# The channel MLP of an attention-mixer-MoE kernel: plain float32 products in place of three on split operands

### Which function is being tuned?

```python
# attention: B=4, H=8, S=576, D=64; the result is x of shape (4, 576, 512)
def _moe_ref(x, w_tok1, w_tok2, w_ch1, w_ch2):
    xt = x.transpose(0, 2, 1)
    h = np.maximum(xt @ w_tok1, 0.0) @ w_tok2
    u = x + h.transpose(0, 2, 1)                     # (4, 576, 512)
    h2 = np.maximum(u @ w_ch1, 0.0) @ w_ch2          # 512 -> 1536 -> 512
    return (u + h2).astype(np.float32)

def reference(...):
    x = _attn_ref(q, k, v)          # pooled attention + local attention, heads side by side
    x = _moe_ref(x, ...)            # token MLP, then channel MLP
    return _moe2_ref(x, ...)        # 4 causal attention experts, top 2 mixed by a gate
```

### What does the change do?

The channel MLP's weights and activations are no longer split. `wc1` and `wc2` land as float32 and are used so; `ch1` and `ch2` make one float32 matmul a product, on `U` itself and on `h2`, the float32 ReLU output that ScalarE writes. The heads and remainders of `wc1`, `wc2`, `u` and `h` go, with their semaphores. `wc2` now lies beside `wc1`; the expert weights get room of their own and land during the third chunk, and the experts' activations lie where `wc1` and `wc2` were.

```diff
@@ units_order / mlp_order
-        if n == UNITS:
-            steps.append(("split_u", 0))
...
-        if z + 1 < NCHUNK:
-            steps.append(("split_u", z + 1))
-        else:
+        if z == 2:
             steps += [("proj_weight", k) for k in range(MT)]
             steps += [("out_weight", k) for k in range(2)]
+        if z + 1 == NCHUNK:
             steps += [("split_x", 0, k) for k in range(MT)]
...
-        (wc1h, wc1l), at_free = place(
-            at_w1, ("wc1h", [P, MT, CH], F32R), ("wc1l", [P, MT, CH], F32R))
+        (wc1, wc2), at_free = place(
+            at_w1, ("wc1", [P, MT, CH], F32), ("wc2", [P, CT, DM], F32))
...
+        (h2,), end2 = place(at_h, ("h2", [P, CT, CHUNK], F32))
...
@@ sync
                 elif kind == "proj_weight":
...
-                        sp.wait_ge(ch1_done, CT * NCHUNK)
+                        sp.wait_ge(second_done, 2 * MT * B)
@@ tensor: ch1
-                if z == m == 0:
-                    pe.wait_ge(wc1_lo, NWC1)
+                if m == 0 and (z == 0 or batch_of(z) != batch_of(z - 1)):
+                    pe.wait_ge(*drained["second", batch_of(z), 2 * MT - 1])
                 for k in range(MT):
-                    if m == 0:
-                        pe.wait_ge(ul_done, MT * z + k + 1)
-                    w = slice(m * P, (m + 1) * P)
-                    done = three(psum[:, t, 0:CHUNK], wc1h[:, k, w], wc1l[:, k, w],
-                                 uch[:, k, :], ucl[:, k, :], k == 0, k == MT - 1)
+                    if z == m == 0:
+                        for c in range(3):
+                            pe.wait_ge(s_wc1[3 * k + c], 16)
+                    done = mm(psum[:, t, 0:CHUNK], wc1[:, k, m * P:(m + 1) * P], U[:, k, chunk(z)],
+                              k == 0, k == MT - 1)
@@ tensor: ch2
-                    w = slice(d * P, (d + 1) * P)
-                    done = three(psum[:, t, 0:CHUNK], wc2h[:, k, w], wc2l[:, k, w],
-                                 hh[:, k, :], hl[:, k, :], k == 0, k == CT - 1)
+                    done = mm(psum[:, t, 0:CHUNK], wc2[:, k, d * P:(d + 1) * P], h2[:, k, :],
+                              k == 0, k == CT - 1)
@@ scalar
-            def wc1_weight(i):
-                _, hi, landed, _ = wc1_piece(i)
-                act.wait_ge(s_wc1[i], 16)
-                copy(hi, landed).then_inc(wc1_hi, 1)
...
-                act.activation(hh[:, m, :], psum[:, bank["ch1", z, m], 0:CHUNK],
-                               ACT.Relu).then_inc(hh_done, 1)
+                act.activation(h2[:, m, :], psum[:, bank["ch1", z, m], 0:CHUNK], ACT.Relu
+                               ).then_inc(drained["ch1", z, m][0], 1)
@@ vector
-            def ch1(z, m):
-                dve.wait_ge(hh_done, CT * z + m + 1)
-                relu_rest(hl[:, m, :], psum[:, bank["ch1", z, m], 0:CHUNK], hh[:, m, :]
-                          ).then_inc(drained["ch1", z, m][0], 1)
```

More of the change, by code:

```diff
@@ L328, in bass_attention_mixer_moe @@
         (uh, ul), at_h = place(at_free, ("uh", [P, MT, S], F32R), ("ul", [P, MT, S], F32R))
[L329 to L339, removed]
+        (h2,), end2 = place(at_h, ("h2", [P, CT, CHUNK], F32))
+        (wph, wpl, woh, wol, ot, p_e, outs, pTh, pTl), end3 = place(
+            end2, ("wph", [P, MT, PROJ], F32R), ("wpl", [P, MT, PROJ], F32R),
             ("woh", [P, 2, DM], F32R), ("wol", [P, 2, DM], F32R),
             ("ot", [P, S], F32), ("p_e", [P, 4, S], F32),
[L342 to L345, removed]
+            ("outs", [P, 2, DM], F32),
+            ("pTh", [P, 2, PT_COLS], F32R), ("pTl", [P, 2, PT_COLS], F32R))
+        (oh, ol), end_o = place(at_h, ("oh", [P, 4, S], F32R), ("ol", [P, 4, S], F32R))
+        assert end_o <= end2
+        (qh, ql, kh, kl, vph, vpl, scT, nmx, sums, lg, cmp_, cmp2, rank, gw, gmax, scl, scw, tri,
+         tri2), end4 = place(
+            at_w1,
             ("qh", [P, 2, S], F32R), ("ql", [P, 2, S], F32R),
@@ L348, in bass_attention_mixer_moe @@
             ("vph", [P, ST, NE, P], F32R), ("vpl", [P, ST, NE, P], F32R),
[L349 to L352, removed]
+            ("scT", [P, S], F32),
             ("nmx", [P, 4], F32), ("sums", [P, 2, ST, 2], F32), ("lg", [P, ST, NE], F32),
@@ L357, in bass_attention_mixer_moe @@
             ("tri", [P, NE, NE], F32), ("tri2", [P, NE, NE], F32))
-        assert max(end, end2, end4) <= nc.sbuf_usable_end
+        assert end4 <= at_free and max(end, end3) <= nc.sbuf_usable_end
         raw = {name: nc.alloc_sbuf_tensor_at(name + "_raw", shape, F32, offset=raw_at[name])
                for name, shape in (("wt1l", [P, ST, TOK]), ("wt2l", [P, KT, S]),
-                                   ("wc1l", [P, MT, CH]), ("wc2l", [P, CT, DM]),
-                                   ("wpl", [P, MT, PROJ]), ("wol", [P, 2, DM]))}
+                                       ("wpl", [P, MT, PROJ]), ("wol", [P, 2, DM]))}
         psum = ctx.enter_context(nc.psum_tensor("psum", [P, 8, 512], F32))
@@ L392, in bass_attention_mixer_moe @@
         first_done, h1h_done, second_done = sem("first_done"), sem("h1h_done"), sem("second_done")
-        tok_hi, tok_lo, wc1_hi, wc1_lo = sem("tok_hi"), sem("tok_lo"), sem("wc1_hi"), sem("wc1_lo")
-        wc2_hi, wc2_lo_pool, wc2_lo_dve = sem("wc2_hi"), sem("wc2_lo_pool"), sem("wc2_lo_dve")
+        tok_hi, tok_lo = sem("tok_hi"), sem("tok_lo")
         proj_hi, proj_lo, wo_hi, wo_lo = sem("proj_hi"), sem("proj_lo"), sem("wo_hi"), sem("wo_lo")
-        uh_done, ul_done = sem("uh_done"), sem("ul_done")
-        ch1_done, hh_done, ch2_done = sem("ch1_done"), sem("hh_done"), sem("ch2_done")
+        ch1_done, ch2_done = sem("ch1_done"), sem("ch2_done")
         v_zero, made3 = sem("v_zero"), sem("made3")
@@ L428, in chunk @@
             return slice(z * CHUNK, (z + 1) * CHUNK)
-        def lo_on_dve(k):
-            return k % 3 != 0
         def tok_piece(i):
@@ L443, in wc1_piece @@
             cols = slice(c * DM, (c + 1) * DM)
[L444 to L448, removed]
+            return w_ch1[k * P:(k + 1) * P, cols], wc1[:, k, cols]
         def proj_piece(k):
@@ L572, in _ @@
                 elif kind == "wc1_weight":
-                    src, _, landing, _ = wc1_piece(*at)
+                    src, landing = wc1_piece(*at)
                     sp.dma_start(landing, src).then_inc(s_wc1[at[0]], 16)
@@ L578, in _ @@
                     (k,) = at
[L579 to L584, removed]
+                    sp.dma_start(wc2[:, k, :], w_ch2[k * P:(k + 1) * P, :]).then_inc(s_wc2[k], 16)
                 elif kind == "proj_weight":
@@ L751, in ch2 @@
                         if z == 0:
[L752 to L755, removed]
-                    w = slice(d * P, (d + 1) * P)
-                    done = three(psum[:, t, 0:CHUNK], wc2h[:, k, w], wc2l[:, k, w],
-                                 hh[:, k, :], hl[:, k, :], k == 0, k == CT - 1)
+                            pe.wait_ge(s_wc2[k], 16)
+                    done = mm(psum[:, t, 0:CHUNK], wc2[:, k, d * P:(d + 1) * P], h2[:, k, :],
+                              k == 0, k == CT - 1)
                 done.then_inc(ch2_done, 1)
@@ L961, in first @@
                                ACT.Relu).then_inc(h1h_done, 1)
[L963 to L972, removed]
             def ch1(z, m):
@@ L1069, in _ @@
             does = {"exps": exps, "pooled_exps": pooled_exps, "turns": turns, "values": values,
-                    "spread": spread, "tok_weight": tok_weight, "wc1_weight": wc1_weight,
-                    "wc2_weight": wc2_weight, "turn_x": turn_x, "first": first,
-                    "split_u": split_u, "ch1": ch1, "split_x": split_x, "proj_qk": proj_qk,
+                    "spread": spread, "tok_weight": tok_weight, "turn_x": turn_x, "first": first,
+                    "ch1": ch1, "split_x": split_x, "proj_qk": proj_qk,
                     "proj_v": proj_v, "compare": compare, "expert_scores": expert_scores,
@@ L1331, in _ @@
                     "norm_local": norm_local, "norm_pooled": norm_pooled, "spread": spread,
-                    "turn_x": turn_x, "first": first, "second": second, "split_u": split_u,
-                    "wc2_weight": wc2_weight, "ch1": ch1, "ch2": ch2, "proj_weight": proj_weight,
+                    "turn_x": turn_x, "first": first, "second": second, "ch2": ch2, "proj_weight": proj_weight,
                     "out_weight": out_weight, "split_x": split_x, "proj_qk": proj_qk,
@@ L1374, in tok_weight @@
                 rest(lo, landed, hi).then_inc(tok_lo, 1)
[L1376 to L1385, removed]
             def proj_weight(k):
@@ L1448, in _ @@
             does = {"pool_v": pool_v, "norm_local": norm_local, "tok_weight": tok_weight,
-                    "wc1_weight": wc1_weight, "wc2_weight": wc2_weight, "proj_weight": proj_weight,
+                    "proj_weight": proj_weight,
                     "out_weight": out_weight, "split_x": split_x, "consts3": consts3,
```

### What does the profiler show before the change?

How to read it: one execution, slowest core, us unless ns; L and a number is a source line. 1 busy time by engine, 2 the same in 40 slices (tenths; PEclk the granted TensorE clock), 3 DMA queues, 4 the chain that set the end, 5 groups by cost and what they waited for, 6 DMA issues and landing times.

```text
span 793.4 us, 16285 instructions
## 1 busy us (share of the span) xinstructions
PE 753.2 (95%) x6816; PEld 676.9 (85%) x6816; DVE 366.6 (46%) x842; ACT 268.6 (34%) x792; POOL 124.4 (16%) x140
## 2 busy tenths in 40 slices
PE   3898988889999999999999999999999999999997
PEld 2677867778999999999999999987888788788776
DVE  5886776854344221222302213436444654744542
ACT  1655454443332120211202112034344444445441
POOL 3553342320011000000000001712101300200000
PEclk9999989979999999999999999999699999999997
DMA  7665343310120000000000003000000100100011
GB/s 236 177 197 154 108 127 113 102 56 32 38 93 2 0 1 1 1 1 1 1 1 1 0 1 103 5 1 2 1 1 1 61 1 1 55 7 2 14 47 60
DMA packets 34920, 35.75 MB, mean 45 GB/s; under 512 B 2656, under 2 KB 24352, under 8 KB 34848
## 3 DMA queue, kind: packets, MB, share of 16 engines
q1 hardware_dynamic: 34848, 34.72, 14.1%
HBM read 29.99 MB, written 4.72 MB: 44 GB/s over the span
## 4 chain that ended last, share of the span: by engine, by line
PE 84%; DVE 9%; issue 3%; ACT 2%; DMA 1%; SPq 1%; POOL 0%; DVEq 0%; ACTq 0%; POOLq 0%
PE psum L609 76%; PE psum L814 3%; PE psum L687 2%; PE psum L651 1%; PE psum L702 1%; PE psum L659 1%; DVE s_loc L1118 1%; PE psum L846 1%; DVE m_loc L1116 1%; DVE s_loc L1111 1%; DVE nmx L1281 1%; DVE nm L1124 1%; DVE xl L1083 1%; ACT p_e L1026 1%; DVE s_loc L1112 0%
## 5 line engine op out<-in xcount | busy, mean ns | idle before, releaser
L980 ACT ACTIVATE hh<-psum 128x384 fp32r<-128x384 f32 x72 | 35.4, 492 | 233.8 <-PE psum L609 233.7
L609 PE MATMUL psum<-uch,wc1h 128*128 128x384 f32 x288 | 96.7, 336 | 0.0
L609 PE MATMUL psum<-ucl,wc1h 128*128 128x384 f32 x288 | 96.3, 334 | 0.0
L609 PE MATMUL psum<-uch,wc1l 128*128 128x384 f32 x288 | 96.3, 334 | 0.0
L609 PE MATMUL psum<-hh,wc2h 128*128 128x384 f32 x288 | 96.2, 334 | 0.0
L609 PE MATMUL psum<-hl,wc2h 128*128 128x384 f32 x288 | 96.2, 334 | 0.0
L609 PE MATMUL psum<-hh,wc2l 128*128 128x384 f32 x288 | 96.2, 334 | 0.0
L1171 DVE SCALAR_TENSOR_TENSOR hl<-psum,hh 128x384 fp32r<-128x384 f32 x72 | 40.1, 557 | 110.2 <-ACT hh L980 110.2
L1026 ACT ACTIVATE p_e<-psum,nmx 128x128 f32<-128x128 f32 (+4 forms) x80 | 45.6, 570 | 92.0 <-DVE nmx L1281 92.0
L1206 DVE TENSOR_TENSOR U<-psum,U 128x384 f32<-128x384 f32 x24 | 13.3, 556 | 107.1 <-PE psum L609 107.1
L1083 DVE TENSOR_TENSOR pTl<-psum,pTh 128x128 fp32r<-128x128 f32 (+2 forms) x96 | 39.8, 430 | 36.3 <-ACT pTh L880 35.7
(11 more groups left out here) (160 smaller groups left out, 1730.2 us busy)
## 6 DMA issues: line engine op xcount, KB each, us to landing
v_win<-v SPq DMA_DIRECT2D x64, 80.0 KB
k_in<-kT SPq DMA_DIRECT2D x16, 291.0 KB, 4.0
q_in<-qT SPq DMA_DIRECT2D x16, 288.0 KB, 3.1
v_rows<-v SPq DMA_DIRECT2D x32, 144.0 KB
out<-outs SPq DMA_DIRECT2D x16, 256.0 KB, 2.0
wc1l_raw<-w_ch SPq DMA_DIRECT2D x12, 256.0 KB, 3.3
wc2l_raw<-w_ch SPq DMA_DIRECT2D x12, 256.0 KB, 4.2
wpl_raw<-w_proj SPq DMA_DIRECT2D x4, 386.0 KB, 4.7
```

Source lines behind the costliest of these rows:

```text
L609: return pe.matmul(o, lhsT, rhs, start=first, stop=last, skip_group_check=True)
L980: act.activation(hh[:, m, :], psum[:, bank["ch1", z, m], 0:CHUNK], ACT.Relu).then_inc(hh_done, 1)
```

### How long did it take before?

| | |
|---|---|
| time, median of 3 runs | 794.27 us (792.2 to 796.66) |
| the profiled execution's own time | 795.59 us |
| its span in the profile | 793.4 us |
| TensorE (PE) busy | 753.2 us, 95% of the span, 6816 records |
| VectorE (DVE) busy | 366.6 us, 46% |
| ScalarE (ACT) busy | 268.6 us, 34% |
| GpSimd (POOL) busy | 124.4 us, 16% |
| PE in the chain that ended last | 84%; line 609, the matmul helper, alone 76% |
| the six groups of the channel MLP's matmuls | 288 records each, 96.2 to 96.7 us busy each |
| granted TensorE clock, mean | 0.968 |

### Did it help?

Change in run time: +8.4%.

The changed kernel takes 860.66 us (median of 4 runs, 859.65 to 861.08) against 793.64 us (median of 4 runs, 792.2 to 796.66): 67 us more. The ratio on record is 1.0837, 95% interval 1.0803 to 1.0871. The profiled execution took 861.08 us with a span of 859.3 us.

What follows compares the result with a forecast made beforehand. The prediction took TensorE in the channel MLP to bound the kernel. From 794 us, 85 us more for plain float32 products and 4 us given back made 875 us, range 858 to 900.

Steps and rivals of the forecast that it cites:

- TensorE sets the stage: Channel MLP: TensorE has no idle time, 1,728 split matmuls of 173 ns, 299 us; work taken off other engines is off the path.
- a plain product is two records: Channel MLP: one plain float32 product is two matmuls, each at two cycles a column, as read from the attention's products.
- The size of a product: Channel MLP: 2 x (320 + 13) = 667 ns against 519; over 576 products 85 us more.
- The 4 us given back: Around the channel MLP's two ends: weight splits and waits go, taken as 4 us less.
- The strongest way to the other side: Channel MLP: a record streams one cycle a column, a product costs 347 ns, about 695 us; chance of faster 0.10.

### Why was the prediction right?

The kernel is slower because a plain float32 product of 128x384 occupies TensorE for 645 ns where three matmuls on split operands occupied it for 520 ns, in a stage, the channel MLP, in which TensorE is never idle. 576 products at 125 ns are 72 us, and the stage went from 317.4 to 388.5 us, 71.1 us more. The forecast was 875 us in a range of 858 to 900; measured were 860.66.

- That TensorE sets the stage: right. With a fourth split matmul added to every product the kernel took 896.28 us and the MLP grew by 99.9 us, 173 ns for each of the 576. The 60 us of VectorE's work that the change removed bought nothing.
- That a plain product is two records (two matmuls in the trace) of two cycles a column: right. Cut into matmuls of 192 columns, the records came every 162.5 ns, in place of every 322.5 for 384 columns; that is 0.833 ns a column, two cycles at 2.4 GHz, twice per product. Four passes over the columns stand against three. With plain products in the first half of the MLP alone the kernel took 830.95 us, and the MLP grew by 35.8 us, half of the whole.
- The size of a product, forecast at 667 ns: 22 ns too high, 13 us over 576 products. This is the term that was mis-sized. The forecast put 13 ns on top of the columns' 320 ns for each record, as a split record takes 173 ns for 160 ns of columns. A plain record has 2.5 ns on top, at 384 columns and at 192. The trace of the kernel before showed this already: its four float32 transposes of 128 columns start 108 to 109 ns after one another, 2 ns over two cycles a column. The forecast read 120 ns, because it divided a time that also holds the step of 155 ns from the last transpose to the matmul behind it. With 645 ns the sum would have been 794 + 72 - 4 = 862 us.
- The 4 us given back at the MLP's two ends by splits and waits that go: the size was close by luck, and the place was wrong. The MLP begins 0.4 us later than before, and inside it some 1 us comes back (71.1 us more in place of 72). The experts are 5.6 us shorter, where the instructions are the same and the granted clock falls for a shorter time: in all the stage loses 13.8 us of full-speed time before and 6.9 after. That compares one execution of each kernel. Over the traces of all six kernels the stage loses 6.9 to 13.8 us, and between 266 and 268 us are left at full clock. With the expert weights landing late again the kernel took 863.54 us and its experts lost 11 us to the clock; with early landing and matmuls of 192 columns they lost 10.4. What lets the clock fall for a longer or shorter time from trace to trace was not settled.
- The strongest way to the other side, one cycle a column and 695 us, rested on four attention products done in 0.65 us, 81 ns for each of 8 records of 144 columns. The starts in the trace of the kernel before speak against it: the records begin in pairs, 13 ns apart, and after a first step of 173 ns a pair follows a pair every 122 to 123 ns, which is two cycles a column (120 ns) and 2.5 ns. So two records ran at once. That these are the products of two heads, each on 64 columns of the array, fits the kernel's placing, but the trace does not name the halves. The Trainium skill, "TensorEngine Tiling (Array Packing)", "Key Properties", says that different tiles can load and multiply in parallel; the pairs 13 ns apart agree.

### What carries over to other kernels?

Price a change of matmul precision in passes over the columns, from the distance between starts of full-array records and not from their durations, from a group's total or from packed small products. Here float32 is four passes and the three-way split is three, so in a stage bound by TensorE the split takes a fifth less time (520 ns against 645), although it costs the other engines some 105 us. Take what a record costs beyond its columns from records of the same kind. Work taken off engines that wait for TensorE is worth nothing. A difference of a few microseconds in a stage whose instructions did not change is first to be held against the granted clock of that stage, and against the spread of one kernel's own executions.

### What was not expected of the hardware?

A split record (float32r) of 384 columns takes 13 ns on top of one cycle a column, a plain float32 record 2.5 ns on top of two. Split records of other widths in the same kernel bear this out: those of 256, 288 and 320 columns start every 120, 132 and 147 ns (medians at the full clock), 12 to 14 ns over one cycle a column, and those of 512 every 232 ns, 19 ns over. It does not hang on how long the columns take: the plain records of 192 columns stream for the same 160 ns as the split ones of 384 and come every 162.5 ns, the split ones every 173.3. Nor does the load of weights explain it, which lasts 190 ns for the one and 188 ns for the other. So a fourth split matmul (693 ns a product) costs 48 ns more than true float32 (645 ns) for the same four passes. The Trainium skill, "TensorE: Matmul & The Clock Gate", "Wait — 56ns, not 53.3ns?", gives about 2.5 ns per matmul at the full clock, measured on bf16; the plain records here agree with it at 2.5 ns, the split ones at 13 ns do not. Why the split form pays more was not tried.
